# Two-way attention and two MLPs on one core: state softmax ahead of the tokens' in the transposes, both state exponentials together, states loaded behind x of batch 0

**Profiler page.** How to read it: one execution, slowest core, us unless ns; L and a number is a source line. 1 busy time by engine, 2 the same in 40 slices (tenths; PEclk the granted TensorE clock), 3 DMA queues, 4 the chain that set the end, 5 groups by cost and what they waited for, 6 DMA issues and landing times.

```text
span 1451.5 us, 20323 instructions
## 1 busy us (share of the span) xinstructions
PE 1434.4 (99%) x7856; PEld 1160.4 (80%) x7856; DVE 775.9 (53%) x1257; ACT 594.1 (41%) x1115; POOL 92.9 (6%) x79
## 2 busy tenths in 40 slices
PE   8899999999999999999999999999999999999999
PEld 6699777777777777777788888888888888888887
DVE  5874343334343333333666656566665666657655
ACT  7843232323332333333444444444444444535443
POOL 4621000002020000023000000000000000000000
PEclk9999999999999999999999999999999999999999
DMA  8722010102020202011111001010010101000000
GB/s 259 251 87 74 1 44 1 44 1 73 1 73 1 73 0 73 0 59 59 68 48 58 1 0 58 0 58 0 0 58 0 58 0 38 24 12 30 15 1 29
DMA packets 37305, 62.88 MB, mean 43 GB/s; under 512 B 4336, under 2 KB 27888, under 8 KB 34288
## 3 DMA queue, kind: packets, MB, share of 16 engines
q1 hardware_dynamic: 36144, 61.61, 12.7%
q10 hardware_dynamic: 1088, 0.26, 0.1%
HBM read 39.85 MB, written 22.02 MB: 43 GB/s over the span
## 4 chain that ended last, share of the span: by engine, by line
PE 93%; issue 2%; DVE 2%; POOL 1%; DMA 1%; ACT 1%; SPq 0%; POOLq 0%; DVEq 0%; ACTq 0%
PE bank L25 30%; PE bank L26 30%; PE bank L27 30%; PE bank L557 3%; DMA x_stage<-in_x_dram 1%; POOL x_sb L401 1%; DVE wcl L1054 0%; POOL a L407 0%; DVE sum L1001 0%; DVE abl L1071 0%; ACT wch L846 0%; PE bank L509 0%; DVE ab L1069 0%; ACT a2t L784 0%; DVE eps L1004 0%
## 5 line engine op out<-in xcount | busy, mean ns | idle before, releaser
L909 ACT CAST gh<-g 128x512 fp32r<-128x512 f32 (+1 forms) x144 | 86.2, 598 | 305.6 <-DVE g L1130 305.6
L1069 DVE TENSOR_TENSOR ab<-ab,bank 128x512 f32<-128x512 f32 (+1 forms) x108 | 71.0, 657 | 248.2 <-PE bank L27 230.8
L1120 DVE SCALAR_TENSOR_TENSOR neg<-third,h 128x512 f32<-128x512 f32 (+1 forms) x144 | 95.5, 663 | 154.4 <-ACT third L916 154.2
L25 PE MATMUL bank<-abh,wo 128*128 128x512 f32 (+1 forms) x432 | 165.8, 384 | 0.7 <-DVE abl L1071 0.6
L26 PE MATMUL bank<-abl,wo 128*128 128x512 f32 (+1 forms) x432 | 163.2, 378 | 0.0
L27 PE MATMUL bank<-abh,wo 128*128 128x512 f32 (+1 forms) x432 | 162.9, 377 | 0.0
L25 PE MATMUL bank<-ath,swh 128*128 128x512 f32 x384 | 149.4, 389 | 0.0
L26 PE MATMUL bank<-atl,swh 128*128 128x512 f32 x384 | 149.4, 389 | 0.0
L27 PE MATMUL bank<-ath,swl 128*128 128x512 f32 x384 | 149.4, 389 | 0.0
L859 ACT COPY ab<-bank 128x512 f32<-128x512 f32 (+1 forms) x108 | 60.9, 564 | 203.5 <-PE bank L27 181.8
L1113 DVE TENSOR_TENSOR gl<-g,gh 128x512 fp32r<-128x512 f32 (+1 forms) x144 | 95.4, 663 | 87.3 <-ACT gh L909 87.1
(11 more groups left out here) (137 smaller groups left out, 2936.8 us busy)
## 6 DMA issues: line engine op xcount, KB each, us to landing
x_stage<-in_x_dram SPq DMA_DIRECT2D x32, 256.0 KB, 5.0
x_d<-y SPq DMA_DIRECT2D x8, 1024.0 KB, 5.0
x_raw<-x_d SPq DMA_DIRECT2D x8, 1024.0 KB, 6.3
out_dram<-y SPq DMA_DIRECT2D x7, 1024.0 KB, 4.5
at_d<-at SPq DMA_DIRECT2D x8, 512.0 KB, 4.0
at_raw<-at_d SPq DMA_DIRECT2D x8, 512.0 KB, 5.7
stage<-in_moe_w_in_dram SPq DMA_DIRECT2D x16, 256.0 KB, 4.3
stage<-in_moe_w_out_dram SPq DMA_DIRECT2D x16, 256.0 KB, 4.6
```

The lines of the kernel that those rows point to most:

```text
L25: pe.matmul(out, w_hi, m_hi, start=first, stop=False)
L909: act.copy(gh[(first_g + f) % 3][:, 0:n], g[f % 2][:, 0:n]).then_inc(g_high, 1)
L1069: dve.tensor_tensor(ab[:, 0:n], ab[:, 0:n], hidden_bank(idx, f, 1)[:, 0:n], ALU.mult).then_inc(ab_done, 1)
L1120: dve.scalar_tensor_tensor(out=neg[s][:, 0:n], in0=third[s][:, 0:n], scalar=1.0, in1=h[s][:, 0:n], op0=ALU.subtract, op1=ALU.mult).then_in ...
```

**Timings so far.**

- time, median of 3 runs: 1452.38 us (1451.99 to 1453.55)
- the profiled execution: 1453.3 us, span 1451.5 us
- TensorE matmul busy: 1434.4 us (99%)
- VectorE busy: 775.9 us (53%)
- ScalarE busy: 594.1 us (41%)
- GpSimd busy: 92.9 us (6%)
- chain that ended last: PE 93%, issue 2%, DVE 2%, POOL, DMA, ACT 1% each
- granted TensorE clock, mean: 0.999

**Reference program.**

```python
scores = scale * np.matmul(x, state.transpose(0, 1, 3, 2))
a = np.exp(scores - scores.max(-1, keepdims=True))
a /= a.sum(-1, keepdims=True) + 1e-09
xread = np.matmul(a, state)
scores2 = scale * np.matmul(state, x.transpose(0, 1, 3, 2))
a2 = np.exp(scores2 - scores2.max(-1, keepdims=True))
a2 /= a2.sum(-1, keepdims=True) + 1e-09
sread = np.matmul(a2, x)
y = np.concatenate([xread, sread], axis=2)   # -> 4608 tokens x 512
y = (y @ w_a) * (y @ w_b) @ w_out
h = y @ w_in
out = (h - np.tanh(h)) @ w_out2
```

**Patch.**

- SyncE issues the loads of the states of batches 0 to 3 behind x of batch 0; before, ScalarE issued them from its own queue.
- TensorE transposes all four units of x before the states in the first two iterations; in every iteration the transposes of `a2` (batch i-1) come before those of `a1` (batch i-2), and in the last one before the state products of chunk 0. The ring's order follows.
- ScalarE computes both exponentials of the state between the x copies of units 1 and 2 (before, one there and one behind unit 3), copies `a2` ahead of `a1`, and starts the tokens' exponentials before it copies `a1`; the copies of the transposed states come behind the x copies.
- VectorE takes both maxima of the tokens before both subtractions, and adds epsilon to the states' sums in an instruction that stands apart from the reciprocal.
- The first hidden product of the first MLP does all its matmuls with `x1h` first, and waits for `x1l` only then.

```diff
--- before.py
+++ after.py
@@ -229,18 +229,18 @@
         for i in range(B + 1):
             if i < B:
                 for u in range(KC):
-                    if u == 2 and i < 2:
-                        note(("t", i), stt_copied, i + 1)
                     note(("x", i, u), xt_copied, KC * i + u + 1)
+                if i < 2:
+                    note(("t", i), stt_copied, i + 1)
             if 0 < i < B:
                 for half in range(2):
                     note(("s", i - 1, half), shifted, 2 * (i - 1) + half + 1)
+            if i > 0:
+                for half in range(2):
+                    note(("a2", i - 1, half), a2t_copied, 2 * (i - 1) + half + 1)
             if 1 < i < B:
                 note(("a1", i - 2, 0), at_dve, i - 1)
                 note(("a1", i - 2, 1), at_act, i - 1)
-            if i > 0:
-                for half in range(2):
-                    note(("a2", i - 1, half), a2t_copied, 2 * (i - 1) + half + 1)
 
 
         late = [(name, j, half) for name, j in (("s", B - 1), ("a1", B - 2), ("a1", B - 1)) for half in range(2)]
@@ -286,6 +286,8 @@
                              wo1_v[:, 2 * k:2 * k + 2, :]).then_inc(wo_loaded[k % 2], 16)
 
             load_x(0)
+            for b in range(B // 2):
+                load_state(b)
             load_x(1)
             for b in range(B // 2, B):
                 load_state(b)
@@ -564,14 +566,15 @@
                 pe.matmul(sr_ps[:, 0:P], ident[:, :], ident[:, :], start=True, stop=True)
             for i in range(B + 1):
                 if i < B:
-                    x_transposes(i, (0, 1))
+                    x_transposes(i, range(KC))
                     if i < 2:
                         state_transposes(i)
-                    x_transposes(i, (2, 3))
                 if 0 < i < B:
                     score_transposes(i - 1)
                 if i > 1:
                     read_transpose(i - 2)
+                if i > 0:
+                    a2_transposes(i - 1)
                 if 1 < i < B:
                     a1_transposes(i - 2)
                 if i == B:
@@ -582,8 +585,6 @@
                     pe.wait_ge(at_act, B - 2)
                     pe.wait_ge(a2t_copied, 2 * (B - 1))
                     state_products(0)
-                if i > 0:
-                    a2_transposes(i - 1)
                 if i < B:
                     scores(i)
                 if i > 0:
@@ -597,7 +598,17 @@
             read_transpose(B - 1)
 
             def hidden(idx, f, which, n):
-                if idx == 0:
+                if idx == 0 and f == 0 and which == 0:
+
+                    pe.wait_ge(x1_high, B)
+                    for u in range(KC):
+                        pe.matmul(hidden_bank(0, 0, 0)[:, 0:n], wch[0][:, u, 0, :], x1h[:, u, :], start=u == 0, stop=False)
+                    for u in range(KC):
+                        pe.matmul(hidden_bank(0, 0, 0)[:, 0:n], wcl[0][:, u, 0, :], x1h[:, u, :], start=False, stop=False)
+                    pe.wait_ge(x1_low, B)
+                    for u in range(KC):
+                        mm = pe.matmul(hidden_bank(0, 0, 0)[:, 0:n], wch[0][:, u, 0, :], x1l[:, u, :], start=False, stop=u == KC - 1)
+                elif idx == 0:
                     for u in range(KC):
                         mm = split_product(pe, hidden_bank(idx, f, which)[:, 0:n], (wch[f % 3][:, u, which, :], wcl[f % 3][:, u, which, :]),
                                            (x1h[:, u, :], x1l[:, u, :]), u == 0, u == KC - 1)
@@ -650,7 +661,6 @@
                                        (abh[f % 2][:, 0:n], abl[f % 2][:, 0:n]), f == 0, f == F1 - 1)
                 mm.then_inc(y1_mm, 1)
 
-            pe.wait_ge(x1_low, B)
             for idx in range(NB + 1):
                 n = BLK if idx else TAIL
                 for f in range(F1):
@@ -741,11 +751,6 @@
 
         @block.scalar
         def _(act):
-            def load_state(b):
-                rows = slice((b % 4) * NS, (b % 4 + 1) * NS)
-                act.dma_start(sn[rows, b // 4, :].rearrange("n (h d) -> n h d", h=H),
-                              state_v[b, :, :, :]).then_inc(s_loaded[b // 4], 16)
-
             def copy_state(grp):
                 act.wait_ge(ring_mm, ring_count(("t", grp)))
 
@@ -788,29 +793,24 @@
                 for e in range(2):
                     act.copy(st[:, e, :], st_ps[e][:, :]).then_inc(st_copied, 1)
 
-            for b in range(B // 2):
-                load_state(b)
             for i in range(B):
                 copy_x(i, 0)
                 copy_x(i, 1)
-                if i == 0:
-                    copy_state(0)
-                else:
+                if i > 0:
                     exp_states(i - 1, 0)
-                if i == 1:
-                    copy_state(1)
-                    exp_states(0, 1)
+                    exp_states(i - 1, 1)
                 copy_x(i, 2)
                 copy_x(i, 3)
-                if i > 1:
-                    exp_states(i - 1, 1)
+                if i < 2:
+                    copy_state(i)
                 if i > 1:
                     copy_reads(i - 2)
-                    copy_a1(i - 2)
                 if i > 0:
                     copy_a2(i - 1)
                     if i < B - 1:
                         exp_tokens(i - 1)
+                if i > 1:
+                    copy_a1(i - 2)
                 copy_scores(i)
 
             exp_states(B - 1, 0)
@@ -977,15 +977,19 @@
                     key = ("s", i, half)
                     dve.wait_ge(ring_mm, ring_count(key))
                     v = bank_of(key)[:, :].rearrange("p (g n) -> p g n", n=NS)
+                    dve.reduce_max(max1[:, half * 2 * H:(half + 1) * 2 * H], v, AX_X).then_inc(max1_done, 1)
+                for half in range(2):
+                    v = bank_of(("s", i, half))[:, :].rearrange("p (g n) -> p g n", n=NS)
                     m = max1[:, half * 2 * H:(half + 1) * 2 * H]
-                    dve.reduce_max(m, v, AX_X).then_inc(max1_done, 1)
                     dve.wait_ge(max1_done, 2 * i + half + 1)
                     dve.tensor_tensor(a1[i % 2][:, 2 * half:2 * half + 2, :].rearrange("p c (h n) -> p (c h) n", n=NS), v,
                                       m.unsqueeze(2).to_broadcast([P, 2 * H, NS]), ALU.subtract).then_inc(shifted, 1)
 
-            def invert_states(i):
+            def eps_states(i):
                 dve.wait_ge(exp2_done, 2 * (i + 1))
                 dve.tensor_scalar(eps2[:, :], sum2[:, :], EPS, None, ALU.add).then_inc(eps2_done, 1)
+
+            def invert_states(i):
                 dve.wait_ge(eps2_done, i + 1)
                 dve.reciprocal(inv2[:, :], eps2[:, :]).then_inc(inv2_ready, 1)
 
@@ -1022,15 +1026,19 @@
                     scale_reads(i - 2)
                 if i > 0:
                     shift_tokens(i - 1)
+                    eps_states(i - 1)
+                if i > 1:
+                    read_remainder(i - 2)
+                if i > 0:
                     invert_states(i - 1)
                 if i > 1:
-                    read_remainder(i - 2)
                     copy_a1(i - 2)
                 if 0 < i < B - 1:
                     invert_tokens(i - 1)
                 max_states(i)
             scale_reads(B - 2)
             read_remainder(B - 2)
+            eps_states(B - 1)
             invert_states(B - 1)
 
             def sw_remainder(k, e):
```

**Predicted.** TensorE runs almost without a gap behind the attention stage, so time saved there should reach the end whole. Gains of 1.3 + 1.2 + 0.5 + 0.3 = 3.3 us gave 1449.1 us, range 1447.4 to 1451.4 us.

**Effect.** Run time stayed within half a per cent, down by 0.15%.

The changed kernel takes 1449.82 us (median, 1449.14 to 1451.39) against 1452.14 us of the kernel before (1451.66 to 1454.89): ratio 0.9985, 95% interval 0.9979 to 0.9991, so 2.3 us or 0.15% faster. The execution profiled after took 1451.01 us.

The account below looks back on a forecast made before the run.

Parts of the forecast that it names:

- 1.3 us at the start: First state scores: state transposes behind all of batch 0's x would let scores start near 10 us, not 11.57; gain 1.3 us.
- 1.2 us in the iterations: Steady attention iterations: earlier state transposes let tokens' exponentials, sum and next maximum start earlier; 0.2 us in each of six.
- 0.5 us and 0.3 us at the end: Attention's end: last state transposes skip 1.02 us of state products, 0.5 us; first hidden product starts before the remainder, 0.3 us.
- faster by over 0.2%: Whole kernel: outcome given chance 0.56, against 0.37 for within 0.2% and 0.07 for slower.
- the idle time in the rows, 0.39 us: Steady iteration of 7.63 us: TensorE stands idle 0.24 and 0.15 us, of which 0.2 us was counted as gain.
- The fear that the delayed x copies hold the ring up: Steady iterations: both exponentials now delay two x copies, which hold ring banks, and ScalarE is nearly full.
- first scores at 11.57 us: Start: first state transposes wait 1.21 us for the state load, with half of x's transposes behind them.
- the states would still arrive at about 8 us: Start: behind batch 0's x, state arrival stays about 8 us, leaving 1.1 us transposes and 0.6 us copy before scores.
- the forecast for slower: Six iterations: TensorE waits some 0.6 us more in each for second exponential and x copies, ending near 1455.5 us; chance 0.07.

Follow-up runs that it names:

- the new start alone: Kernel before with states of batches 0 to 3 loaded behind x of batch 0 and all four x transposes ahead of the state transposes: 1452.31 against 1452.01 us.
- the end alone: Kernel before with the last a2 transposes ahead of chunk 0's state products and x1h matmuls before the wait for x1l: 1451.88 us, ratio 0.9999.
- middle and end: Whole change with state loads from ScalarE's queue and state transposes between x units 1 and 2, as before: 1449.58 us, ratio 0.9982 against the kernel before.

**Why the prediction was right in its sum and wrong in its terms.**

The forecast was 1449.1 us (1447.4 to 1451.4), as a sum of 1.3 us at the start, 1.2 us in the iterations, 0.5 us and 0.3 us at the end. Measured: 1449.82 us, 2.3 us or 0.15% under before (0.09 to 0.21%). The range held it, the direction was right; "faster by over 0.2%" was given 0.56 and did not come. The terms add to a gain of 3.3 us, 1.0 us more than was measured, and even that nearness is luck in part: the start was put 1.3 us and the end 0.4 us too high, the iterations 0.6 us too low.

**Main cause of the gain: the shorter iterations.** With the middle of the change alone (both state exponentials together, `a2` ahead of `a1`, tokens' exponentials ahead of the copy of `a1`, VectorE's order) the kernel took 1450.05 us, 1.96 us of the whole 2.32. Its trace has iterations of 7.27 us instead of 7.63, and 44.47 us instead of 46.23 from the state scores of batch 1 to those of batch 7. Before, ScalarE copied `a1` and `a2` ahead of the tokens' exponentials, which started 0.63 us behind the state scores; VectorE's sum, reciprocal and next state maximum followed them, and the transposes of the reads waited 0.24 us for VectorE. Now the exponentials start 0.18 us ahead of the scores, VectorE is done in time, and TensorE's only wait left for another engine is 0.22 us, for the second exponential of the state.

**The iterations were undersized (0.2 us each, 1.2 us in all; measured 0.36 us and 1.8 us).** The mechanism, tokens' exponentials that start earlier, was the predicted one. The step that failed took the idle time in the rows, 0.39 us, as a ceiling and discounted it. From the start of the score transposes to that of the read transposes it was 1.28 us, now 0.88: 0.40 us at this one place where the row shows 0.24 us of idle time. The other 0.16 us lay under the end that the trace models for a group of matmuls: in the changed kernel the score transposes are given until 36.85 us, and the read transposes start at 36.69. The fear that the delayed x copies hold the ring up did not come true: 0.22 us is all that stands before `a2`.

**Which part of the middle does it.** The two exponentials together, alone, left the tokens' exponentials 0.62 us behind the scores, iterations at 7.68 us and the time at 1452.07 against 1452.01 us. All of the middle but VectorE's order brought the exponentials level with the scores (0.00 us) and reached 7.26 us an iteration, yet the kernel took 1450.88 us, 0.8 us more than with it: batch 5 to 6 took 7.70 and batch 6 to 7 7.96 us instead of 7.27 and 7.64, and batch 1 to 2 8.00 instead of 7.76. Between batch 5 and 6 a VectorE addition on 128x2 elements was issued 0.07 us behind the start of a GpSimd cast and lasted 0.98 us instead of 0.17; with VectorE's new order it starts 0.09 us ahead of the cast. In the kernel before it started 0.10 us ahead of it with the old order, so this part of the gain hangs on which instruction happens to come first. In batch 6 to 7 another such addition, for the tokens (128x32), lasted 1.03 us behind a cast. From batch 1 to 2 the old order by itself is slower: maximum, subtraction, maximum, subtraction took 2.73 us instead of 2.49, and the whole iteration is 0.24 us longer. The prediction did not name VectorE's order at all. `a2` ahead of `a1` and the tokens' exponentials ahead of the copy of `a1` were never run apart. The copy of `a1` takes 0.59 us, nearly the 0.63 us by which the exponentials moved without VectorE's order, so the second is the likelier, but that is argued and not shown.

**The start was wrong: 1.3 us predicted, nothing measured.** Two steps failed. The first read "first scores at 11.57 us" as the price of the late state load. In that execution the granted clock was 0.50 from 8 to 11 us; kernels with the old start and a full clock have their first scores at 10.05 to 10.41 us, with the new start alone at 10.14 us and with the whole change at 10.61 us. The second took it that the states would still arrive at about 8 us when loaded behind x of batch 0: their transposes began at 8.80 and 9.26 us, with the old start and a full clock at 7.65 to 8.01 us. The order did what was hoped (1.34 us from the state transposes to the scores instead of 2.40), and the later arrival took it back. The kernel with the new start alone took 1452.31 against 1452.01 us: the state loads now stand ahead of x of batch 1 in one queue, its last unit comes about 1.8 us later, TensorE waits for it (0.31 us) and does the transposes of the next states only behind it; the score transposes of batch 0 then begin 4.00 us behind the first scores instead of 3.26, and the iteration from batch 1 to 2 grows from about 7.7 to 8.19 us. How much the queue and how much the order adds was not run apart. With the rest of the change the start costs 0.1 us in the traces (1449.58 us with the old start, 1449.82 us with the new one).

**The end was oversized: 0.8 us predicted, 0.40 us in the trace** (12.54 instead of 12.94 us from the last state scores to the first product of a and b; the median of the end alone was 1451.88 against 1452.01 us). The order gave its 0.55 us, but most was lost one step on: VectorE scaled the reads only behind a small addition that GpSimd's subtraction held for 2.38 us, and behind a weight remainder of 1.21 us.

**No side of the forecast for slower came.** The 0.6 us more of waiting in each of six iterations did not show in any run. Its price was off as well: six times 0.6 us is 3.6 us, which on top of 1452.4 us less the 2.1 us of start and end gives about 1453.9 us, not the 1455.5 us that was given.

What stays open: the times alone don't separate the parts (each interval is 1.3 us to either side); that they are told apart rests on the iterations in the traces. The parts' medians add to 1.8 us, the whole has 2.32; the difference lies inside those intervals.

**What to carry to other kernels.**

Look at the granted clock of the very stretch before a row there becomes a term of a sum: here the wait for the state load was followed by half-speed matmuls, and the term built on both was worth nothing. When a load is moved behind another in a queue, count when it will land there, and not only what no longer stands behind it. In a software pipeline with four nearly full engines ask of every piece of work which consumer sits in the loop that sets the period, and serve that one first; here, by the traces, the tokens' exponentials were in it and the copy of `a1`, which stood ahead of them, was not. Take the possible gain from start-to-start distances, not from the idle time printed beside an instruction.

**What the runs showed of the hardware.**

**Executions with a short stretch of low clock in the attention stage took 1.2 to 2.3 us more than the median of their kernel, and the stretch comes and goes between executions.** Before: 0.50 from 8 to 11 us, that execution 1453.3 us against a median of 1452.14. After: 0.68 over 65 to 70 us, 1451.01 against 1449.82. The kernel with middle and end but the old start: 0.91 over the first and 0.75 over the second 10 us, 1451.91 against 1449.58:

```profile
0.00:10.00 10.00, 6.74 (x35) 6.26 (x36) 0.00 (x0) 3.30 (x5) 4.53 (x13) 0.91 0.84 237
10.00:20.00 10.00, 8.90 (x86) 5.57 (x88) 4.00 (x8) 7.26 (x16) 3.53 (x6) 0.75 0.96 293
```

In the last of these the clock was 0.50 from about 8.2 to 15 us. Ahead of the fall in the changed kernel TensorE had been idle 1.42 us and then 0.17 us; the kernels with the end alone and with middle and end have the same two gaps in their traces and kept 2.4 GHz there. The Trainium skill (TensorE: Matmul & The Clock Gate, section What's actually happening) says that the monitor behind the clock looks at windows that do not start with the kernel; that the same program keeps its clock in one execution and loses it in another agrees with it. Whether the new end makes the fall likelier isn't settled.

**A tiny VectorE instruction can last as long as a GpSimd one.** An addition of a constant on 128x2 elements took 0.17 us alone, 0.98 us behind a GpSimd cast of 1.04 us and 2.38 us behind a GpSimd subtraction of 2.38 us, while a reciprocal of the same 128x2 elements ran in 0.15 us in the middle of a GpSimd cast. Large instructions are held as well: in the kernel before, VectorE's weight remainder, a subtraction on 128x1024 elements, started inside GpSimd's subtraction and lasted 3.18 us instead of 1.21. The Trainium skill (SBUF — State Buffer, section Who interferes with whom) says that `tensor_scalar` can take the pair of ports that VectorE shares with GpSimd and that whoever issues first blocks the other for the whole instruction; the traces agree: 0.07 us behind the cast the addition was held, 0.09 us ahead of it it was not. Closer than that the printed starts don't tell who was first: in the kernel before, the addition stands 0.01 us behind GpSimd's subtraction (68.39 and 68.38 us) and ran in 0.16 us.
